# Pooled values by 32-column selection matrices from a second load, and preparations in another order

## The diff under test

Every unit gets a second load of its v, `vr_in`: 2 x 2 groups of 128 tokens, each token on a partition of its own. For each half of the pooled values, two matmuls with one 128 x 32 matrix turn 128 tokens into 32 sums each, written to output partitions 0 to 31 and 32 to 63; a third takes the last 8 sums (partitions 64 to 71) from 32 tokens of a window. None adds to another.

The preparation of the weights of block 1 (`sum_s(1)`, `split_a(1)`, `split_s(1)`, and the load and store that go with it) moves from the first units of attention to the end of attention and block 0. GpSimd's `split_b`, `sum_t` and the first `split_s` are issued as two instructions of part of the columns each, and their order among the last `pool_qk` is another.

```diff
+QUADS = P // POOLED
+REST = QT - 2 * QUADS
+REST_BLOCK = (2, 4)
...
+            vr_in = ab("vr_in", [P, AHEAD, 2, 2, P])
...
-            gather = ab("gather", [KB, 2, 3, QT])
+            gather = ab("gather", [P, QUADS + 2 * REST])
...
             def load_v(u, slot):
+                sp.dma_start(vr_in[:, slot].rearrange("p n w d -> p (n w d)"), v_rows[u]).then_inc(v_in[slot], 16)
                 sp.dma_start(vw_in[:, slot].rearrange("p a d -> p (a d)"), v_win[u]).then_inc(v_in[slot], 16)
...
                 if c == 0:
                     keep_a(0)
-                    keep_a(1)
                 if c == 1:
                     load_a(2)
-                    load_a(3)
...
-                nc.gpsimd.tensor_tensor(b_mat[p % 2][:, 1, m], b_source(m), b_mat[p % 2][:, 0, m].bitcast(F32),
-                                        ALU.subtract).then_inc(b_lo, 1)
+                for c in range(2):
+                    last = nc.gpsimd.tensor_tensor(b_mat[p % 2][:, 1, m, c], b_source(m)[:, c],
+                                                   b_mat[p % 2][:, 0, m, c].bitcast(F32), ALU.subtract)
+                last.then_inc(b_lo, 1)
...
             pool_qk(0, 1)
             sum_s(0)
-            sum_s(1)
+            pool_qk(0, 2)
             split_a(0)
-            pool_qk(0, 2)
+            pool_qk(0, 3)
             split_s(0)
-            pool_qk(0, 3)
-            split_a(1)
-            split_s(1)
...
             split_b(0, 2)
             sum_t(0, 0)
+            pool_qk(ROUNDS - 1, 2)
             sum_t(0, 1)
-            pool_qk(ROUNDS - 1, 2)
-            sum_t(0, 2)
-            sum_t(0, 3)
             split_b(0, 3)
             pool_qk(ROUNDS - 1, 3)
-            for n in range(4, MATS):
-                split_b(0, n)
-            sum_s(2)
+            sum_t(0, 2)
+            split_b(0, 4)
+            sum_t(0, 3)
+            sum_s(1)
+            split_b(0, 5)
+            split_b(0, 6)
...
-                if 0 < F < STEPS - 1 and fresh(F + 1):
+                if F < STEPS - 1 and fresh(F + 1):
                     split_a(F + 1)
                     split_s(F + 1)
...
             exps_full(1, 1)
-            split_a(1)
-            split_s(1)
             unit(1, 1)
...
                 for n in range(2):
-                    for w, blk in enumerate(POOL_BLOCKS[n]):
-                        last = nc.tensor.matmul(gathered(n), gather[:, n, w, :], vw_in[0:KB, slot, blk, :],
-                                                start=(w == 0), stop=(w == 2))
+                    for w in range(2):
+                        nc.tensor.matmul(gathered(n, QUADS * w, QUADS * (w + 1)), gather[:, 0:QUADS], vr_in[:, slot, n, w, :],
+                                         start=True, stop=True)
+                    last = nc.tensor.matmul(gathered(n, 2 * QUADS, QT),
+                                            gather[0:KB, QUADS + REST * n:QUADS + REST * (n + 1)],
+                                            vw_in[0:KB, slot, REST_BLOCK[n], :], start=True, stop=True)
                 last.then_inc(v_gathered, 1)
```

More of the change, by code:

```diff
@@ L38 @@
 V_ROWS = 128
-POOL_BLOCKS = ((0, 1, 2), (2, 3, 4))
-OWN = tuple(K0[1:]) + (SEQ,)
+QUADS = P // POOLED
+REST = QT - 2 * QUADS
+REST_BLOCK = (2, 4)
 FULL = BLOCKS - 1
@@ L104, in pooled_group, with build @@
     return 2 * head + half
-def build(nc, qk_t, v_win, constants, gathers, w_in, w_out, out):
+def build(nc, qk_t, v_win, v_rows, constants, gathers, w_in, w_out, out):
     with ExitStack() as ctx:
@@ L240, in last_scores, with gathered @@
             return ps[0:QB, SCORE_BANK[1][head], LAST_COL:LAST_COL + KB]
-        def gathered(n):
-            return ps[0:QT, OUT_BANK[1], 256 + P * n:256 + P * (n + 1)]
+        def gathered(n, a, b):
+            return ps[a:b, OUT_BANK[1], 256 + P * n:256 + P * (n + 1)]
         def pooled_scores(head):
@@ L341, in _ @@
             load_v(0, 0)
-            sp.dma_start(gather[:].rearrange("p n w m -> p (n w m)"), gathers).then_inc(gather_in, 16)
+            sp.dma_start(gather[:], gathers).then_inc(gather_in, 16)
             load_a(1)
@@ L384, in _ @@
                     reload_o(F)
-                if 0 < F < STEPS - 1 and fresh(F + 1) and nth(F + 1) + 2 < LAYERS * FB:
+                if F < STEPS - 1 and fresh(F + 1) and nth(F + 1) + 2 < LAYERS * FB:
                     load_a(nth(F + 1) + 2)
@@ L451, in split_s @@
                 pool.wait_ge(s_hi, n + 1)
[L452 to L455, removed]
+                for a, b in ((3, 5), (5, MATS)) if F == 0 else ((3, MATS),):
+                    last = nc.gpsimd.tensor_tensor(mat[:, 1, a:b].rearrange("p a c n -> p (a c n)"),
+                                                   s_raw[:, F % 2, 1, a:b].rearrange("p a c n -> p (a c n)"),
+                                                   mat[:, 0, a:b].rearrange("p a c n -> p (a c n)").bitcast(F32),
+                                                   ALU.subtract)
+                last.then_inc(s_lo, 1)
             def split_o(F):
@@ L478, in sum_t @@
                 dst, a, b = ((x11, x12, x11), (x12, x22, x12), (x22, x22, x11), (x21, x21, x22))[n]
-                nc.gpsimd.tensor_tensor(dst, a, b, ALU.subtract).then_inc(t_sum, 1)
+                for c in range(2):
+                    last = nc.gpsimd.tensor_tensor(dst[:, c], a[:, c], b[:, c], ALU.subtract)
+                last.then_inc(t_sum, 1)
             pool_qk(0, 1)
             sum_s(0)
-            sum_s(1)
+            pool_qk(0, 2)
             split_a(0)
-            pool_qk(0, 2)
+            pool_qk(0, 3)
             split_s(0)
-            pool_qk(0, 3)
-            split_a(1)
-            split_s(1)
             with pool.Fori(1, ROUNDS - 1) as h:
@@ L516, in _ @@
                     sum_t(p + 1, SUM_AT[f])
-                if 0 < F < STEPS - 2 and fresh(F + 2):
+                if F < STEPS - 2 and fresh(F + 2):
                     sum_s(F + 2)
@@ L966, in weigh_full @@
                 pe.wait_ge(pt_ready, 4 * u + 2)
-                pe.wait_ge(v_in[slot], 16 * (rounds + 1))
+                pe.wait_ge(v_in[slot], 32 * (rounds + 1))
                 if not isinstance(u, int) or u > 0:
@@ L1183, in lay_out @@
         w_out.append(outward(o).reshape(FB, P, DM))
-    gather = np.zeros((KB, 2, 3, QT), np.float32)
+    rows = by_unit.reshape(UNITS, 2, SEQ // 2, P)[:, :, :2 * P].reshape(UNITS, 2, 2, P, P).transpose(0, 3, 1, 2, 4)
+    gather = np.zeros((P, QUADS + 2 * REST), np.float32)
+    for token in range(P):
+        gather[token, token // POOLED] = 1.0
     for n in range(2):
[L1186 to L1190, removed]
+        for m in range(REST * POOLED):
+            gather[SEQ // 2 * n + 2 * P + m - K0[REST_BLOCK[n]], QUADS + REST * n + m // POOLED] = 1.0
     constants = np.zeros((P, P + BLOCKS * KB), np.float32)
@@ L1195, in lay_out @@
         "qk_t": np.concatenate([per_unit(q), per_unit(k)], axis=2), "v_win": windows,
-        "constants": constants, "gathers": gather.reshape(KB, -1),
+        "v_rows": np.ascontiguousarray(rows).reshape(UNITS, P, 4 * P),
+        "constants": constants, "gathers": gather,
         "w_in": np.stack(w_in), "w_out": np.stack(w_out),
```

## The program it belongs to

```python
q_d = q.reshape(B, H, Sd, 4, D).mean(axis=3)      # k_d and v_d likewise, Sd = 144
out_up = np.repeat(sm_attn(q_d, k_d, v_d), 4, axis=2)
mask = np.abs(pos[:, None] - pos[None, :]) < 4
out_local = softmax(where(mask, scale * q @ k.T, -1e9)) @ v
x = (out_up + out_local).transpose(0, 2, 1, 3).reshape(2304, 512)
x = (sigmoid(x @ w_gate) * (x @ w_val)) @ w_out                      # layer 1
g = x @ w_gate2
return (g * sigmoid(g) * (x @ w_val2)) @ w_out2                      # layer 2
```

## The kernel as it stood

| | before |
|---|---|
| time, median of 3 runs | 985.36 us (984.32 to 987.04) |
| profiled execution | 991.86 us, span 990.1 us |
| mean granted TensorE clock | 0.986 of full speed |
| PE busy | 969.2 us (98%) |
| DVE busy | 752.6 us (76%) |
| ACT busy | 339.8 us (34%) |
| POOL busy | 308.5 us (31%) |
| chain that ended last: PE | 79% of the span |
| DMA | 228.55 MB, mean 231 GB/s |

### Profiler output for the unedited kernel

The page is one execution under the profiler, slowest core; times in us unless marked ns, Lnnn a source line. Parts: engine busy times, 40 slices in busy tenths (PEclk is TensorE's granted clock), DMA queues, the critical chain, the costliest instruction groups (busy, mean ns, idle before and its releaser), DMA issues.

```text
span 990.1 us, 16833 instructions
## 1 busy us (share of the span) xinstructions
PE 969.2 (98%) x6200; PEld 939.0 (95%) x6200; DVE 752.6 (76%) x1257; ACT 339.8 (34%) x861; POOL 308.5 (31%) x248
## 2 busy tenths in 40 slices
PE   8899889999999999999999999999999999999998
PEld 5788679999999999999999999999999999999998
DVE  6888886868767777667677678788787787777776
ACT  6688774444312122112122333433221221211111
POOL 6533733988810200000200577986002000000000
PEclk8999889999999999999999999999999999999999
DMA  6245446876697555576555687766975555765552
GB/s 239 100 147 202 156 162 229 327 290 269 266 360 277 195 208 226 217 293 233 191 210 225 225 309 287 268 261 252 335 271 223 198 191 195 260 241 220 201 192 85
DMA packets 41666, 228.55 MB, mean 231 GB/s; under 512 B 4354, under 2 KB 4732, under 8 KB 32380
## 3 DMA queue, kind: packets, MB, share of 16 engines
q1 hardware_dynamic: 41596, 227.62, 61.4%
HBM read 156.83 MB, written 70.78 MB: 230 GB/s over the span
## 4 chain that ended last, share of the span: by engine, by line
PE 79%; DVE 2%; issue 1%; ACT 0%; DVEq 0%
PE ps L1066 17%; PE ps L1067 17%; PE ps L1068 17%; PE ps L1075 10%; PE ps L1076 10%; PE ps L1077 10%; DVE b_mat L779 0%; DVE ps L855 0%; DVE h_mat L789 0%; ACT h_mat L673 0%; DVE value L853 0%; DVE ps L850 0%; DVE y_sum L805 0%; DVE gate L844 0%; DVE u L821 0%
## 5 line engine op out<-in xcount | busy, mean ns | idle before, releaser
L1066 PE MATMUL ps<-b_mat,a_mat 128*128 128x384 f32 x1008 | 337.3, 335 | 2.0 <-issue 1.8
L1068 PE MATMUL ps<-b_mat,a_mat 128*128 128x384 f32 x1008 | 336.7, 334 | 0.0
L1067 PE MATMUL ps<-b_mat,a_mat 128*128 128x384 f32 x1008 | 336.7, 334 | 0.0
L666 ACT ACTIVATE ps<-gate 128x768 f32<-128x768 f32 x72 | 58.8, 817 | 404.3 <-DVE gate L844 404.3
L1075 PE MATMUL ps<-h_mat,o_mat 128*128 128x384 f32 x576 | 193.0, 335 | 1.0 <-DVE h_mat L789 0.9
L1077 PE MATMUL ps<-h_mat,o_mat 128*128 128x384 f32 x576 | 192.5, 334 | 0.0
L1076 PE MATMUL ps<-h_mat,o_mat 128*128 128x384 f32 x576 | 192.4, 334 | 0.0
L1066 PEld LDWEIGHTS ps<-b_mat,a_mat 128*128 128x128 f32 x1008 | 189.2, 188 | 3.3 <-issue 2.8
L1067 PEld LDWEIGHTS ps<-b_mat,a_mat 128*128 128x128 f32 x1008 | 189.2, 188 | 0.0
L1068 PEld LDWEIGHTS ps<-b_mat,a_mat 128*128 128x128 f32 x1008 | 189.2, 188 | 0.0
L805 DVE TENSOR_TENSOR y_sum<-ps,y_sum 128x384 f32<-128x384 f32 x240 | 132.8, 554 | 64.0 <-PE ps L1077 64.0
(11 more groups left out here) (88 smaller groups left out, 1188.1 us busy)
## 6 DMA issues: line engine op xcount, KB each, us to landing
a_mat<-a_kept SPq DMA_DIRECT2D x48, 1792.0 KB, 7.3
a_kept<-a_mat SPq DMA_DIRECT2D x24, 1792.0 KB, 7.7
o_mat<-o_kept SPq DMA_DIRECT2D x48, 512.0 KB, 7.5
a_raw<-in_w_in SPq DMA_DIRECT2D x24, 512.0 KB, 3.6
o_kept<-o_mat SPq DMA_DIRECT2D x24, 512.0 KB, 3.8
qk_in<-in_qk_t SPq DMA_DIRECT2D x16, 576.0 KB, 4.4
x_raw<-activations SPq DMA_DIRECT2D x6, 1536.0 KB, 10.4
o_raw<-in_w_out SPq DMA_DIRECT2D x24, 256.0 KB, 2.8
```

Source lines behind the costliest of these rows:

```text
L666: nc.scalar.activation(both, gate[:], ACT.Sigmoid).then_inc(sig_done, 1)
L1066: nc.tensor.matmul(dst, w[:, 0, :], x[:, 0, :], start=(c == 0), stop=False)
L1067: nc.tensor.matmul(dst, w[:, 0, :], x[:, 1, :], start=False, stop=False)
L1068: last = nc.tensor.matmul(dst, w[:, 1, :], x[:, 0, :], start=False, stop=(c == 1))
```

## Timing with the edit

The edit saved 0.77% of the run time.

The kernel after takes 980.16 us (median of 11 runs, 977.52 to 982.55), the kernel before, beside it, 986.78 us (11 runs). The medians lie 6.6 us apart. The ratio worked out from all these runs, which is used from here on, is 0.9923 with a 95% interval of 0.990 to 0.9945: 7.6 us faster (5.4 to 9.9).

The account below looks back on a forecast made before the run. The prediction took TensorE to bound the middle of attention (20.00 of 20 us busy). From 985.4 us it took 5 us for ten undisturbed pairs and 4 us for two disturbed stretches: about 976 us, range 967 to 984 us.

Parts of the forecast that it names:

- two disturbed stretches: Attention stage, 20 to 40 and 120 to 140 us: clocks of 0.84 and 0.83, idle TensorE, some 6 us lost each.
- The price of the preparations: Moving the second block's sums and splits out of 20 to 40 and 120 to 140 us: 4 us gained for both.
- The gather of 2.25 us: The time a gather was said to take in the stretches 20 to 40 and 120 to 140 us, against 1.48 us mid-stage.
- GpSimd's idle 8.45 us: A time in which GpSimd sat idle, said to receive the second block's sums and splits from the first stretch.
- 0.7 to 0.9 us were to leave TensorE: Gather of each head pair: 12 passes in about 0.8 us or less instead of 1.48, saving TensorE 0.7 to 0.9 us.
- ten undisturbed pairs: Head pairs in mid-attention, one every 7.62 us: expected about 7.1 us each, 0.5 us less, 5 us in all.
- should hide: The extra load of v, 256 KB per head pair in attention, was expected to cost no time.
- The rival: Mid-attention TensorE, no longer full, loses its clock: ten pairs some 3 us longer each, about 1005 us; chance of slower 0.08.

## Looking back

### Why the prediction was right, and where its terms were off

The forecast was 976 us from 985.4, 9.4 us faster. Measured were 980.2 us, 7.6 us faster than the kernel before beside it. The direction held, and so did the two mechanisms: a gather whose matmuls lie side by side, and GpSimd's preparations taken away from two disturbed stretches. That the sum came out close is in part luck, since errors in its terms cancelled.

**The main cause** is at the start: GpSimd is done with its first preparations before VectorE normalises the second pair of heads, that is, multiplies its local and pooled weights by the inverse sums. These multiplications took 5.57 us before and 2.84 us after, and the third gather came 5.0 us earlier (40.93 to 35.90 us). Two parts of the change bring that about together. One is the moved preparation of the second block's weights, as the prediction said: with it alone put back at the start, the multiplications took 7.06 us, the third gather came at 43.17 us, and 4.1 us of the 7.6 were left. The other the prediction did not have: the new gather's selection matrices are 24 KB instead of 206, and the weights loaded behind them land 7.6 us after their issue instead of 11.6. With the preparations moved but the old gather and its matrices, GpSimd waited 3.80 us for q and k that are loaded there, worked on under the second pair's multiplications, and the time from the first to the third gather stayed at 20.89 us (21.83 before, 15.53 after). With new matrices that leave the gather as long as before it was 15.30 us. So the shorter gather itself is not what the start needs; that it is the load of the matrices was not tested alone.

**How sure the shares are.** The start is shown by the rows: the first to the third gather took 15.3 to 17.0 us in the three kernels that had both parts, and 20.9 to 23.0 us in the five that had not. The times are less sure. The run with the second block's weights put back lies 3.5 us above the kernel after, with an uncertainty of some 3.7 us (an estimate from the two intervals). With GpSimd's old order and undivided instructions put back, mainly at the end of attention, 4.0 us were left, 3.7 less, give or take 3.4; and in the traces 1.7 us were lost before the third gather already. A share of the end is not shown.

**The price of the preparations was too low, and one reading wrong.** The prediction gave 4 us to the two disturbed stretches together. The first alone gained 6.3 us between the first and the third gather of the two profiled executions. The gather of 2.25 us that it placed in these stretches stands at 111.85 us, outside both. And the second block's work did not go into GpSimd's idle 8.45 us, as it said: its sums came before that stretch, its split after it, and 8.56 us of idle time remained.

**The gather became as short as predicted.** 0.7 to 0.9 us were to leave TensorE; 0.84 did, 1.40 to 0.56 us. Made wide again, so that the three matmuls of a half could not lie side by side, it took 1.41 us, and the kernel was 4.9 us below before instead of 7.6 (the intervals overlap). "TensorEngine Tiling (Array Packing)" of the Trainium skill says, under Key Properties, that different tiles can run matmuls in parallel, and under Theoretical Speedup that this is worth up to four times where the small dimension is at most 32. The trace agrees with the first and shows 2.5 times for the three groups here.

**What of it reaches the end was too high.** Forecast were 0.5 us for each of ten undisturbed pairs, 5 us; measured were 0.35 us (7.62 to 7.27), 2.8 us over the eight periods between the third and the eleventh gather. The engines wait for each other in turn there, as the prediction said: TensorE is busy 19.59 of 20 us, VectorE 19.02, and in five of the eight pairs the chain of waits crosses to VectorE. The second load "should hide". Alone it changed the time by nothing that the runs can show (-0.8 us, -3.3 to +1.6), but in the two traces with it and a long gather a pair took 7.82 and 7.88 us, in the two without it 7.62.

**Not counted were two losses.** The first gather comes 1.3 us later. And the first products of the two layers run at the lower clock: 0.61 on average from 140 to 150 us, their passes 0.32 us apart instead of 0.173, so that the stretch up to the first projection takes 24.24 us instead of 22.16. This differs between kernels or executions: the three other traces with the short gather have 24.28, 24.03 and 22.20 us, those with a long one 22.18.

**The rival did not come about as told, but a part of it did.** The prediction feared that TensorE, no longer full, would lose its clock in the middle. There it stayed at 1.00. It lost it where VectorE held it up: with the new gather and the old preparations the clock was 0.67 from 20 to 40 us (0.84 before), the mean over all timed runs 0.983 (0.990 before), and the kernel took 1.2 us more than before (-1.5 to +3.9), although a pair in the middle was 0.48 us shorter. So the gather's gain depends on the preparations being out of the way: gather alone and preparations alone add up to -2.5 us, together they give -7.6. How much of the missing gain was the clock and how much the stretched normalisation was not separated.

### What to carry to other kernels

Before an engine's work is shortened, look at what stops that engine elsewhere: a shorter gather showed no gain while another engine's preparations stretched the normalisation beside it, and some 2.7 us once they were moved (the two intervals overlap). Place background work on GpSimd by what VectorE does at that time, not only by whether GpSimd is free. When a constant changes its shape, look at when the loads behind it land. A change of several parts should be run in parts both ways, each alone and each taken out, since here the parts were worth more together than alone.

### What the runs showed of the hardware

- **VectorE's multiplications with both operands in SBUF are held up by GpSimd's, its reductions from PSUM are not.** p_pool took 0.75 us undisturbed and 2.36 us when, in the kernel before, it began inside a GpSimd split of 1.99 us and ended 0.6 us after it; the reduction over 116x976 from PSUM took 1.17 us on average both from 20 to 40 us, under GpSimd's work, and in the quiet middle. "SBUF — State Buffer" of the Trainium skill says, under Who interferes with whom, that a VectorE instruction with two SBUF inputs contends with a GpSimd instruction that reads SBUF, one of them blocking; the trace agrees.
- **Less work for TensorE went with a lower mean clock.** The new gather with the old preparations ran at a mean granted clock of 0.983 over its timed runs, the same loads of v and preparations with the old gather at 0.992; with the new preparations it was 0.989 with the narrow matrices and 0.995 with the wide ones.
- **Loads behind the old selection matrices landed later.** Behind the old selection matrices (206 KB in 122 rows) 512 KB of weights landed 11.6 or 11.7 us after their issue in three kernels, behind the new ones (24 or 144 KB in 128 rows) after 7.1 to 7.8 us in five.
- **A store came onto the chain.** In the kernel after, the weights of block 1 are stored later, and the next sums wait for that store, 12.85 us. The chain of waits of the kernel after (start us, us, what):

```profile
152.53 2.41 POOL a_mat L454
154.94 1.26 POOL o_mat L464
...
157.07 12.85 DMA a_kept<-a_mat
170.07 0.74 POOL s_raw L440
```

TensorE waited 1.1 us for those weights in all, and the span from the first projection to the end is no longer than before (812.86 and 813.09 us).
